# Reordering the second layer's gate weights around a convolution

## What was changed

The first matrix is staged right behind the first sequence's x and turned ahead of the convolution. Matrices 0, 1 and 2 are multiplied in blocks 0, 2 and 4, and matrices 1 and 2 are turned in blocks 1 and 3. Matrix 3 is turned between the last block's transposes and its logits. The others follow in a chain: each is turned ahead of the product of the one before it, three such pairs ahead of the counts, the rest between the counts and the search. ScalarE copies matrix 3 ahead of the scores. The scores' copy of the logits moves behind the logarithm. The first rows are gathered with the list itself as indices, not with a copy of it. Fourteen matmuls of 512 columns stand between the search and the first transposes.

```diff
 # sync: loads
             load_chunk(0)
-            load_taps(1)
+            stage_w2(0)
 ...  # gate weights
+            load_taps(1)
             load_noise(0)
+            sp.wait_ge(w2_turned_ps, 1)
+            stage_w2(1)
 ...
-            stage_w2(0)
             for g in range(NB - 1):
                 store_block(0, g)
-                if g % 2 == 0 and g // 2 < 3:
-                    sp.wait_ge(w2_turned_ps, g // 2 + 1)
-                    stage_w2(g // 2 + 1)
+                if g in (1, 3):
+                    sp.wait_ge(w2_turned_ps, g // 2 + 2)
+                    stage_w2(g // 2 + 2)
 # gpsimd: first rows
-            pool.wait_ge(routed, 1)
             lists_ready(0)
-            read_rows(0, 0, 0)
+            pool.sem_inc(read_list_seen, 1)
+            gather_rows(0, read_from[0])
 # vector: waits of the scores
-                dve.wait_ge(scored[p], 5)
+                dve.wait_ge(scored[p], 4 if p == 0 else 5)
 ...
+                if p == 0:
+                    dve.wait_ge(scored[p], 5)
 # scalar
+                turn_w2(0)
                 for g in blocks:
 ...
-                    if g % 2 == 1:
-                        turn_w2(g // 2)
+                    if g in (1, 3):
+                        turn_w2(g // 2 + 1)
 ...
-                    if g > 0 and g % 2 == 0:
-                        read_gates(g // 2 - 1, g // 2)
+                    if g in (0, 2, 4):
+                        read_gates(g // 2, g // 2 + 1)
 ...
             front(0, range(NB))
+            turn_w2(GATES_EARLY)
             score(0)
             logarithm(0)
-            for e in range(GATES_EARLY, TURNED_EARLY):
+            copy_logits(0)
+            for e in range(GATES_EARLY + 1, E - 1):
                 turn_w2(e)
             read_counts(0)
-            for e in range(TURNED_EARLY, TURNED_LATE):
-                turn_w2(e)
+            turn_w2(E - 1)
             soft(1)
-            read_gates(GATES_EARLY, TURNED_LATE)
-            turn_w2(E - 1)
-            read_gates(TURNED_LATE, E)
+            read_gates(GATES_EARLY, E)
             split_rows(0)
 # tensor
-            pe.wait_ge(gate_w_loaded, 16 * 9)
 ...  # in convolve
-                        if g % 2 == 1:
-                            turn_w2(g // 2)
+                        if g in (1, 3):
+                            turn_w2(g // 2 + 1)
 ...  # in front
                         transposed(c, NB - 1, part_a, part_b)
+                        turn_w2(GATES_EARLY)
+                    if g == 0:
+                        pe.wait_ge(gate_w_loaded, 16 * 9)
                     if g > 0:
                         logits(c, g - 1)
-                    if 0 < g < NB and g % 2 == 0:
-                        gates_of_w2(g // 2 - 1)
+                    if g in (0, 2, 4):
+                        gates_of_w2(g // 2)
 ...
+            def keep_clock():
+
+                for i in range(WARM):      # WARM = 14
+                    nc.tensor.matmul(ps_h[:, i % 2, :], w1a_hi[0][:, 0:P], w1a_hi[0][:, 0:512], start=True, stop=True)
 ...
+            turn_w2(0)
             front(0, range(NB + 1))
-            for e in range(GATES_EARLY, TURNED_EARLY):
-                turn_w2(e)
-            for e in range(GATES_EARLY, TURNED_EARLY):
+            for e in range(GATES_EARLY, E - 2):
+                turn_w2(e + 1)
                 gates_of_w2(e)
             counts(0)
-            for e in range(TURNED_EARLY, TURNED_LATE):
-                turn_w2(e)
-            for e in range(TURNED_EARLY, TURNED_LATE):
+            turn_w2(E - 1)
+            for e in range(E - 2, E):
                 gates_of_w2(e)
             find_rows()
-            turn_w2(E - 1)
-            gates_of_w2(E - 1)
+            keep_clock()
             transpose_rows(0)
```

More of the change, by code:

```diff
@@ L150, in build @@
         rows_f, token_f = y[:, 0, 0:P], y[:, 1, 0:2 * TP]
-        GATES_EARLY, TURNED_EARLY, TURNED_LATE = 3, 5, 7
+        GATES_EARLY, TURNED_EARLY = 3, 5
         w2_more = sb("w2_more", [P, FC * D])
@@ L163, in build @@
         w2_slot = (0, 0, 0, 0, 1, 2, 3, 0)
-        w2_turned = [*[turned_1] * GATES_EARLY, turned_2, turned_3, turned_2, turned_3, turned_2]
+        w2_turned = [*[turned_1] * GATES_EARLY, turned_3, turned_2, turned_3, turned_2, turned_3]
         assert 3 * 512 <= 7 * TP * E and 3 * 512 <= TP * H * K
@@ L179, in build @@
                                                  (ps_h[:, 3, :], turned_a, ps_y[:, 0, :]))
-        ps_turned = [*[ps_turned_1] * GATES_EARLY, ps_turned_2, ps_turned_3, ps_turned_2, ps_turned_3, ps_turned_2]
+        ps_turned = [ps_turned_3, *[ps_turned_1] * (GATES_EARLY - 1), ps_turned_2, ps_turned_3, ps_turned_2, ps_turned_3, ps_turned_2]
         ps_gates_early = ps_route[:, TP * GW:TP * GW + FC * E].rearrange("p (c g) -> p c g", c=FC)
@@ L271, in build @@
         N_CONST = 11
+        WARM = 14
         SUBS16 = 16 * SUB
@@ L543, in _ @@
             stage_w2(7)
-            sp.wait_ge(w2_turned_ps, 7)
+            sp.wait_ge(w2_turned_ps, E - 1)
             load_chunk(1)
@@ L578, in read_rows, with gather_rows @@
                 nc.gpsimd.tensor_copy(read_now[:, :], read_from[p % 2][:, bass.ds(at * SUB, SUB)]).then_inc(read_copied, 1)
-                pool.wait_ge(read_copied, number + 1)
+                pool.wait_ge(read_copied, number)
                 pool.sem_inc(read_list_seen, 1)
+                gather_rows(p, read_now)
+            def gather_rows(p, rows_of):
                 for u in range(SUB):
@@ L583, in read_rows @@
                         out=row[:, u, 0:XW if p < C else SCALED_W], out_offset=None, in_=x_rows[p],
-                        in_offset=bass.IndirectOffsetOnAxis(ap=read_now[:, u:u + 1], axis=0)).then_inc(rows_loaded, 16)
+                        in_offset=bass.IndirectOffsetOnAxis(ap=rows_of[:, u:u + 1], axis=0)).then_inc(rows_loaded, 16)
             def copy_scales(g):
@@ L762, in invert_exps @@
             def invert_exps(p):
-                dve.wait_ge(scored[p], 4)
+                dve.wait_ge(scored[p], 3)
                 nc.vector.reciprocal(both[:, :, :], d_lane[:, :, :]).then_inc(inverted, 1)
@@ L1290, in score, with copy_logits @@
                     act.wait_ge(scored_cols, TP // COLS[p - 1])
-                src = logits_ahead
-                act.activation(a_lane[:, :, :], src[:, :, E:GW], ACT.Abs).then_inc(scored[p], 1)
-                act.activation(logit[:, :, :], src, ACT.Copy).then_inc(scored[p], 1)
+                act.activation(a_lane[:, :, :], logits_ahead[:, :, E:GW], ACT.Abs).then_inc(scored[p], 1)
                 act.wait_ge(scored[p], 1)
                 act.activation(b_lane[:, :, :], a_lane[:, :, :], ACT.Exp, scale=-1.0).then_inc(scored[p], 1)
-                act.wait_ge(scored[p], 3)
+                act.wait_ge(scored[p], 2)
                 act.activation(d_lane[:, :, :], b_lane[:, :, :], ACT.Copy, bias=1.0).then_inc(scored[p], 1)
             def logarithm(p):
-                act.wait_ge(scored[p], 4)
+                act.wait_ge(scored[p], 3)
                 act.activation(value[:, :, :], d_lane[:, :, :], ACT.Ln).then_inc(scored[p], 1)
+            def copy_logits(p):
+                act.activation(logit[:, :, :], logits_ahead, ACT.Copy).then_inc(scored[p], 1)
             def read_counts(p):
@@ L1372, in turn_w2 @@
                 act.wait_ge(w2_turned_ps, e + 1)
-                if e == 4:
+                if e == GATES_EARLY:
                     act.wait_ge(x_used, 1)
@@ L1416, in side_late @@
                             score(q)
+                            copy_logits(q)
                         with act.If(j == COUNT[p]):
@@ L1585, in convolve @@
                 if g > 0 and g % 2 == 0:
-                    pe.wait_ge(w2_turned_in, g // 2)
+                    pe.wait_ge(w2_turned_in, min(g // 2 + 1, GATES_EARLY))
                 for i, slot in enumerate(CONV_ORDER):
```

## The program it belongs to

```python
# convolution: w = softmax(weight_gen) over 7 taps, 8 heads of 24
out = np.einsum('bshk,bskhg->bshg', w, x_unf)
# layer 1: noisy_logits = x @ w_gate + log1p(exp(x @ w_noise)) * noise; the two best experts
out[mask] += top2_w[mask, k, None] * (np.maximum(x[mask] @ w1[e], 0) @ w2[e])
# layer 2: logits = x @ w_gate; the best expert, its softmax value as the weight
out[mask] = gate_w[mask, None] * (np.maximum(x[mask] @ w1[e], 0) @ w2[e])
```

## The kernel as it stood

| what | value |
|---|---|
| median of three runs | 1185.11 us (1184.13 to 1191.86) |
| the profiled execution | 1187.24 us, span 1185.5 us |
| busy share, TensorE / vector / ScalarE / GpSimd | 92% / 67% / 46% / 45% |
| granted TensorE clock, 40 to 80 us | 0.91 |
| granted clock, 80 to 90, 90 to 100, 100 to 110 us | 0.88, 0.61, 0.56 |
| granted clock, 110 to 120, 120 to 130, 130 to 140 us | 0.67, 0.67, 0.56 |
| TensorE busy, 20 to 40, 40 to 60, 60 to 80 us | 18.5, 19.9, 20.0 us |
| vector engine busy in the same stretches | 20.0, 17.6, 17.2 us |

### One profiled run, no edit

One profiled execution on the slowest core, in us unless ns is written; L12 is line 12 of the kernel. 1 busy time (PEld: TensorE's weight loads), 2 busy tenths in 40 slices (PEclk: granted clock), 3 DMA queues, 4 the chain that ended last, 5 costly groups with the idle time before them and its releaser, 6 DMA issues.

```text
span 1185.5 us, 29313 instructions
## 1 busy us (share of the span) xinstructions
PE 1095.2 (92%) x7880; PEld 1025.7 (87%) x7881; DVE 797.3 (67%) x1432; ACT 545.5 (46%) x1106; POOL 529.9 (45%) x658
## 2 busy tenths in 40 slices
PE   3999999898999999999999999998989888999995
PEld 1779898898999989999999899897878788899994
DVE  8986897899588655456656764546767665556652
ACT  2344344445544434455555434445654534455542
POOL 1000255555445445444445444544544644555552
PEclk9996799899999999999999999999999989999998
DMA  9347242333333233445543332337853533543510
GB/s 278 107 117 203 78 123 68 112 93 106 98 90 93 83 92 100 127 154 175 166 132 119 93 101 80 96 108 248 233 147 111 139 100 100 141 124 107 144 45 23
DMA packets 105112, 143.77 MB, mean 121 GB/s; under 512 B 27818, under 2 KB 82413, under 8 KB 104812
## 3 DMA queue, kind: packets, MB, share of 16 engines
q1 hardware_dynamic: 85612, 99.74, 29.4%
q0 software_dynamic: 19456, 43.53, 12.7%
HBM read 111.53 MB, written 35.09 MB: 124 GB/s over the span
## 4 chain that ended last, share of the span: by engine, by line
PE 66%; DVE 11%; issue 8%; DMA 7%; ACT 3%; DVEq 2%; POOL 2%; ACTq 1%; POOLq 0%; SPq 0%
PE ps_y L1818 18%; PE ps_y L1819 8%; PE ps_h L1756 6%; PE ps_h L1760 5%; PE ps_h L1763 5%; PE ps_h L1757 5%; DMA row<-x_rows,read_now 5%; PE ps_h L1744 4%; PE ps_y L1831 2%; PE ps_h L1594 2%; DVE h_lo L1073 2%; PE ps_x L1733 2%; PE ps_x L1734 2%; DVE prod L718 2%; DMA out_dram<-y,write_now 1%
## 5 line engine op out<-in xcount | busy, mean ns | idle before, releaser
L1818 PE MATMUL ps_y<-w_hl,h_hi 128*128 128x400 f32 (+1 forms) x1344 | 413.9, 370 | 6.8 <-DVE h_lo L1073 6.1
L1073 DVE SCALAR_TENSOR_TENSOR h_lo<-ps_h,h_hi 128x512 fp32r<-128x512 f32 x404 | 259.4, 685 | 153.6 <-ACT h_hi L1461 147.5
L1819 PE MATMUL ps_y<-w_hl,h_lo 128*128 128x200 f32 (+1 forms) x1344 | 342.3, 255 | 0.0
L1461 ACT ACTIVATE h_hi<-ps_h 128x512 fp32r<-128x512 f32 x370 | 202.8, 596 | 211.8 <-PE ps_h L1744 139.6
L582 POOL DMA_INDIRECT row<-x_rows,read_now x202 | 227.1, 1124 | 121.7 <-POOL read_now L578 86.5
L1818 PEld LDWEIGHTS ps_y<-w_hl,h_hi 128*128 128x128 f32 x1344 | 254.9, 190 | 10.7 <-DVE h_lo L1073 9.9
L1819 PEld LDWEIGHTS ps_y<-w_hl,h_lo 128*128 128x128 f32 x1344 | 259.0, 193 | 0.0
L1756 PE MATMUL ps_h<-xa_hi,w1a_hi 128*128 128x256 f32 x672 | 204.2, 304 | 4.7 <-ACT xa_hi L1393 2.5
L1760 PE MATMUL ps_h<-xa_lo,w1a_hi 128*128 128x256 f32 x672 | 192.0, 286 | 0.6 <-DVE xa_lo L1055 0.4
L1757 PE MATMUL ps_h<-xa_hi,w1a_lo 128*128 128x256 f32 x672 | 190.8, 284 | 0.0
L1763 PE MATMUL ps_h<-xb_hh,w1b_hl 128*128 128x256 f32 x672 | 190.2, 283 | 0.3 <-issue 0.3
(11 more groups left out here) (239 smaller groups left out, 1711.2 us busy)
## 6 DMA issues: line engine op xcount, KB each, us to landing
w_raw<-in_moe_w_dram SPq DMA_DIRECT2D x32, 768.0 KB, 5.2
w1a_raw<-in_moe_w_dram SPq DMA_DIRECT2D x32, 512.0 KB, 3.6
w1b_raw<-in_moe_w_dram SPq DMA_DIRECT2D x64, 256.0 KB
x_rows<-tok SPq DMA_DIRECT2D x14, 512.0 KB, 4.7
x_rows<-tok SPq DMA_DIRECT2D x28, 256.0 KB, 3.1
x_pad<-in_x_dram SPq DMA_DIRECT2D x2, 2688.0 KB, 10.6
row<-x_rows,read_now POOLq DMA_INDIRECT x202
x_pad<-y_rows SPq DMA_DIRECT2D x14, 200.0 KB
```

What stands on the lines that cost most here:

```text
L1073: nc.vector.scalar_tensor_tensor(out=h_lo[:, i * GF:(i + 1) * GF, :], in0=ps_h[:, i, :].rearrange("p (f t) -> p f t", f=GF), scalar=0.0, i ...
L1461: act.activation(h_hi[:, i * GF:(i + 1) * GF, :], ps_h[:, i, :].rearrange("p (f t) -> p f t", f=GF), ACT.Relu).then_inc(h_hi_ready, 1)
L1818: nc.tensor.matmul(first, h_hi[:, i, cols], both_w, start=(i == 0), stop=False)
L1819: last = nc.tensor.matmul(second, h_lo[:, i, cols], high_w, start=False, stop=(i == FC - 1))
```

## Expected

TensorE was taken to bound the convolution's second half, and a chain of vector steps, counts and gathers the routing behind it. Gains of 2 + 2 + 0.5 = 4.5 us gave 1180.6 us, range 1176.0 to 1185.0.

## Timing with the edit

Run time stayed within half a per cent, down by 0.42%.

| | before | changed |
|---|---|---|
| median, 20 runs each | 1183.99 us (1179.90 to 1191.86) | 1179.22 us (1172.45 to 1186.54) |
| profiled execution | 1187.24 us, span 1185.5 us | 1176.46 us, span 1174.7 us |
| ratio of times | | 0.9958, 95% interval 0.9942 to 0.9974 |
| TensorE matmul records | 7880 | 7894 |

The change makes the kernel 0.42% faster, 5.0 us by the ratio. The two spans differ by 10.8 us, more than the medians do (1184.0 and 1179.2 us), so what the two traces show has to be added up.

What follows compares the result with a forecast made beforehand.

Steps and rivals of the forecast that it cites:

- The end of the convolution: Sixth block: turning a second-layer matrix there goes away, 0.87 us for eight transposes and half for four others, 1.3 us.
- Behind the convolution: Gate products, 2.7 us, leave the path; last logits at higher clock, about 1 us; scores begin some 5 us earlier.
- The counts: Three turnings and three product sets ahead of the counts end between 100.5 and 107 us; most of the lead lost.
- the prediction's way to a slower kernel: Three queued pairs wholly at low clock put the counts 4 us later, leaving 1187 us; no separate chance given.
- the front: Up to the counts: scores some 5 us earlier, most of it lost at the counts, 2 us credited.
- The first rows: Behind the search: transposes follow the rows' landing at 130.3 us, 1.5 us, plus 0.5 us from the clock fillers hold.
- the gain is what the first tile's start gives: Expert tiles: untouched, so gain comes only from starting them earlier, at most a few microseconds of 1185.
- a faster up product in the first tile gives little: First tile: its down product waits for the vector engine, so a faster up product gives little; no size given.

## Looking back

### Why the prediction was right in its number and partly wrong in its reasons

The main cause of the measured 5.0 us is not the new order. It is the 14 filler matmuls. They lengthen TensorE's code ahead of the tiles, and with them a standstill of 2.1 us goes, and a stretch of half clock behind it, at the step from the fourth to the fifth expert tile. That tile takes 14.7 us before the change and 11.05 us after. Taken out of the changed kernel, the fillers leave a ratio of 0.9989 to the kernel before, within noise of no gain, against 0.9951 with them; and 14 idle matmuls at the very start of the kernel before give 0.9946 (six runs, 0.9926 to 0.9966) with no reordering at all. Between the changed kernel with and without fillers lie 4.5 us by the ratios, with an uncertainty of some 3 us; the profiles put 2.9 us of them into the fifth tile. The prediction had 4.5 us, 1180.6 us, for other reasons. It did not see the standstill, which stood in the trace of before as one TensorE row at 182.57 us that waits 2.12 us for "issue".

The profile shows nothing that the standstill waits for ("issue", 2.12 us). It falls where TensorE leaves the loop over the first expert's tiles, jumps over the code for a half tile, and enters the second expert's code for the first time. On instruction queue 8, the five kernels without the standstill start one piece of 16384 bytes in the first tile, at 132.8 to 138.0 us, where the three with it start none. In those three, a piece arrives 0.1 to 0.4 us before TensorE falls idle, and the next starts to move about when it goes on (182.18 us before the change, where the matmul starts at 182.57). From these times the author takes the standstill for a wait for code; no run shows TensorE waiting for a piece. Such a piece takes 1.1 us, and what the rest of the 2.1 us is stays open.

Step by step:

- **The end of the convolution.** It was to end 1.3 us earlier, since block 5 turns no matrix any more. It ended about 1.2 us later: the last block's sums were copied out from 85.03 us against 83.84 before. The turning was not gone but moved ahead of the convolution, for which the sum had no term. The matrix's transfer lands at 17.34 us, and TensorE's first convolution matmul comes at 19.96 instead of 18.67 us; from there TensorE is never idle (busy for 20.00 of 20 us in each of the stretches 20 to 40, 40 to 60 and 60 to 80 us). This term had the wrong sign, in the changed kernel and in four of the five others with this order (84.67 to 85.36 us); in the fifth the copy came at 82.39 us.
- **Behind the convolution.** The gate products left the path, and the logits ran at full clock (1.00 from 80 to 90 us), as forecast. With the loss above, the scores began 3.5 us earlier, not 5.
- **The counts.** Some 3 of the 5 us won were to be lost, since three turnings and three sets of products wait ahead of the counts. In the profiles either nothing or all is lost, by the clock that the execution got: in three profiles of the same code up to the counts it was 1.00 from 90 to 100 us, with the counts 3.8 to 4.0 us earlier than before; in two more, whose code differs only behind the counts, it was 0.83 and 0.60 there, with the counts at 106.65 and 106.21 us, no gain. Counts 4 us later than before, the prediction's way to a slower kernel, stood in no profile. The mechanism was right and the average fair, but the next step took the gain anyway.
- **From the counts to the search.** The prediction had nothing here. TensorE waits 4.15 us for the last matrix, whose load is issued behind the next expert's weights, and then multiplies at half clock; the search ends at 123.65 instead of 123.80 us. In the two other profiles with that wait and full clock at the counts it ended at 123.28 and 123.01 us, and in the two with the low clock, without the wait, at 124.35 and 123.92 us. So with this order of loads the front brought 0.8 us at most, where 2 us had been credited. With the last matrix loaded earlier, one profile, of the second fastest of twelve runs, started the first tile 4.1 us sooner, but the median stayed (1178.47 us against 1178.86). That the low clock is what takes it back in the other runs is argued from the profiles, not shown.
- **The first rows.** The 1.5 us that free transposes were to give came as 1.9 us (129.83 against 131.74). The filler matmuls were to hold the clock for 0.5 us more; the transposes did run faster, and split rows came at 130.53 against 132.87, 2.3 us in all. But TensorE stood idle between fillers and transposes for 2.46 us and between those and the first tile for 1.50 us, and that tile started at half clock, as it had before the change. Without fillers it started at 131.39 us, with them at 131.77: the fillers' intended use is worth nothing.
- **The start and the end of the kernel.** That the gain is what the first tile's start gives is borne out in its direction alone: with 35 fillers the first up matmul came 2.0 us and the first tile's end 4.7 us later in the profiles, and the median rose by 6.0 us. The profiled execution was the slowest of twelve there, so no rate can be read from these. That a faster up product in the first tile gives little also held: at full clock the down product waited 2.20 us for the vector engine.

So of the forecast 4.5 us, 1.3 to 1.7 us came by an earlier first tile in the two profiles, and 3.7 us came from a place that the sum did not hold. That the number came out near is luck. Even the 1.3 to 1.7 us can't be put down to the new order: the old order with 14 idle matmuls started its first tile 1.55 us earlier too. And the changed kernel without fillers ended its first tile 2.5 us and its fifth 3.3 us earlier than the kernel before in the profiles, but gained only 1.3 us by the ratio, with an interval of 0.9973 to 1.0006. With the standstill gone from both, the new order (0.9951) and the old one (0.9946) are level. So what the reordering by itself is worth lies between nothing and some 3 us, and no run tells it from nothing.

### What to carry to other kernels

Here one row of 2.12 us idle for "issue", at the first matmul of a loop, and a stretch of half clock behind it made a tile 3.7 us longer than in the changed kernel (14.71 against 11.05 us). Look for such rows before an order is tuned, look at when the instruction queues move their pieces, and test them with a few idle matmuls at the start. When a change adds or drops instructions ahead of a loop, its gain has to be compared with that of the old kernel with the same number of idle ones; here the old kernel with 14 idle matmuls was as fast as the changed one. When work moves ahead of a wait, follow the transfers too: the last matrix was multiplied earlier and still loaded in its old place, and work that moves to a seemingly idle start counts from the landing of its data (17.34 us here).

### What the runs showed of the hardware

- Fourteen matmuls of no use at the start of a kernel of 7880 made it 5.5 us faster by the medians (1179.82 against 1185.28 us), and removed a gap of 2.12 us on TensorE some 180 us into it. The gap was 2.12, 2.42 and 2.58 us in the three kernels that had it, and absent in the five others.
- Instruction queue 8 moved pieces of 16384 bytes, 17 or 18 of them in each trace, each in 0.9 to 1.7 us. Between the pieces at 218.6 and 478.4 us none started in the changed kernel, while TensorE ran the loop over pairs of experts for the third to the eighth.
- In two kernels whose code is the same up to there, the granted clock was 1.00 and 0.71, or 0.83 and 0.56, over the stretches 90 to 100 and 100 to 110 us, and a queue on TensorE there ended 4.4 us apart (102.24 and 106.65 us). It is the fall of the clock that differs between these two profiles, as both had 1.00 from 80 to 90 us.
- Behind two idle times of TensorE of 2.46 and 1.50 us, with four transposes between them, the first up matmuls ran at the half level again (0.21 us from start to start at 256 columns), although the transposes had run at the full one (0.11 us at 128 columns). With the idle times down to 0 and 0.47 us the clock stayed at full (1.00 from 130 to 140 us).
- The issue of the last matrix's second transfer, pieces of 256 bytes, held the SyncE queue for 4.94 to 6.38 us in the five profiles where it stood behind the next expert's weights, and for 1.71 us where it stood ahead of them.
